# Two feed-forward layers on one core: from one layer after the other to alternating layers, tile by tile

## The edit

Both layers run in one pipeline of 16 steps a tile: steps 0 to 7 are layer 1's pairs of tile n, steps 8 to 15 are layer 2's pairs of tile n-1. Layer 1's result stays on chip in the tile "mid". The inputs of each layer have one buffer. Layer 1's next input is split in step 12, layer 2's in step 1. Mixing is one VectorE operation a step, in steps 13 to 15 and 0 to 10. Four of the eight roundings g_hi of layer 1 are ScalarE's, where it was two. VectorE adds layer 1's y_b twice, to both halves of the partitions. The second layer's weights are prepared in the first eight steps.

```diff
-        xa_hi = sb("xa_hi", [P, 2, TOK], F32R)
-        xa_lo = sb("xa_lo", [P, 2, TOK], F32R)
-        xb = sb("xb", [P, 2, TOK], F32R)
+class Input:
+    def __init__(self, sb, sem, n):
+        self.a_hi = sb(f"xa_hi{n}", [P, TOK], F32R)
+        self.a_lo = sb(f"xa_lo{n}", [P, TOK], F32R)
+        self.b = sb(f"xb{n}", [P, TOK], F32R)
...
-        s1 = Signals(sem, 1, hi_on_act=(6, 7))
-        s2 = Signals(sem, 2, hi_on_act=(), earlier=s1)
+        HI_ON_ACT = (1, 3, 5, 7)
...
+        def mixes_of(n, s):
+            if isinstance(n, int) and n == 0:
+                if s < 5:
+                    first = (0, 2, 4, 6, 8, 10, 12, 13, 14)
+                    return [(1, m) for m in range(first[s + LEAD], first[s + LEAD + 1])]
+                return [(2, s - 5)]
+            if s < 11:
+                return [(plus(n, 1), LEAD + s)] if like(n) + 1 < TILES else []
+            if s >= 13:
+                return [(plus(n, 2), s - 13)] if like(n) + 2 < TILES else []
+            return []
+        def splits_mixed(n, s):
+            return plus(n, 1) if s == (4 if n == 0 else 12) and like(n) + 1 < TILES else None
+        def splits_mid(n, s):
+            if isinstance(n, int) and (n, s) == (TILES - 1, 12):
+                return n
+            return plus(n, -1) if s == 1 and like(n) >= 1 else None
...
+        def run_steps(eng, step):
+            for s in range(-LEAD, PAIRS):
+                step(0, s)
+            for n in range(1, BATCH):
+                for s in range(STEPS):
+                    step(n, s)
+            with eng.Fori(1, TILES // BATCH - 1) as i:
+                for j in range(BATCH):
+                    for s in range(STEPS):
+                        step((i, j), s)
+            for n in range(TILES - BATCH, LAST + 1):
+                for s in steps_of(n):
+                    step(n, s)
...
+            # TensorE: the start of first_product(n, s), r = s % PAIRS
+                if r == 0:
+                    t = n if is_cos(s) else plus(n, -1)
+                    pe.wait_ge(inp.hi_ready, lin(t, 2, 2))
+                    pe.wait_ge(inp.a_lo_ready, lin(t, 1, 1))
+                    pe.wait_ge(inp.b_lo_ready, lin(t, 1, 1))
...
+            # TensorE
+            def step(n, s):
+                ahead = later(n, s, LEAD)
...
+                if ahead:
+                    first_product(*ahead)
...
+                if s >= 0:
+                    second_product(n, s)
+                if turns_output(n, s):
+                    turn_output(n)
+                if turns_input(n, s):
+                    turn_input(plus(n, 2))
...
+            # ScalarE
+            def step(n, s):
+                third, second, first = later(n, s, LEAD), later(n, s, 2), later(n, s, 1)
...
+                if tile_done_before(n, s):
+                    take_sum(*tile_done_before(n, s))
+                if third and is_cos(third[1]):
+                    round_turns(*third)
+                if second and is_cos(second[1]):
+                    fold(*second)
+                if first and hi_on_act(first[1]):
+                    hi_of_g(*first)
+                if second and is_cos(second[1]):
+                    cosine(*second)
+                if third and not is_cos(third[1]):
+                    exponential(*third)
...
+                if splits_mid(n, s) is not None:
+                    hi_of_mid(splits_mid(n, s))
+                if turns_output(n, s):
+                    take_turned(n)
+                if splits_mixed(n, s) is not None:
+                    hi_of_mixed(splits_mixed(n, s))
...
+            # VectorE
+            def take_sum_b(n, s):
+                done = sums_before(n, s)
+                dve.wait_ge(y_b_lo_ready, done + 1)
+                if is_cos(s):
+                    dve.tensor_tensor(mid_b[0:DB, :], acc_b[0:DB, :], y_b_lo, ALU.add)
+                    dve.tensor_tensor(mid_b[DB:P, :], acc_b[0:DB, :], y_b_lo, ALU.add).then_inc(y_b_ready, 1)
...
+            def step(n, s):
+                third, second = later(n, s, LEAD), later(n, s, 2)
...
+                if tile_done_before(n, s):
+                    take_sum_b(*tile_done_before(n, s))
+                if third and is_cos(third[1]):
+                    reduce_turns(*third)
+                if second and is_cos(second[1]):
+                    cosine_g(*second)
+                    if not hi_on_act(second[1]):
+                        hi_of_g(*second)
+                if third and not is_cos(third[1]):
+                    elu_g(*third)
+                    hi_of_g(*third)
+                if splits_mid(n, s) is not None:
+                    lo_of_b(inputs[1], mid_b, splits_mid(n, s))
...
+                for t, m in mixes_of(n, s):
+                    mix(t, m)
+                if splits_mixed(n, s) is not None:
+                    lo_of_b(inputs[0], mixed[:, 1, :], splits_mixed(n, s))
...
+            # GpSimd
+            def lo_of_a(inp, src, t):
+                pool.wait_ge(inp.hi_ready, lin(t, 2, 2))
+                pool.tensor_tensor(inp.a_lo[:], src, inp.a_hi[:].bitcast(F32),
+                                   ALU.subtract).then_inc(inp.a_lo_ready, 1)
...
+            def step(n, s):
+                third, second = later(n, s, LEAD), later(n, s, 2)
+                if second and is_cos(second[1]):
+                    lo_of_g(*second)
+                if third and not is_cos(third[1]):
+                    lo_of_g(*third)
...
+                if splits_mid(n, s) is not None:
+                    lo_of_a(inputs[1], mid_a, splits_mid(n, s))
+                if splits_mixed(n, s) is not None:
+                    lo_of_a(inputs[0], mixed[:, 0, :], splits_mixed(n, s))
```

More of the change, by code:

```diff
@@ L34 @@
 G_BUFS = 4
+PAIRS = 8
+STEPS = 2 * PAIRS
+BATCH = 4
 class Weights:
@@ L143, in mixed_ffn_kernel @@
         past_zero = sem("past_zero")
[L144 to L150, removed]
-        w_hi, w_lo = sem("w_hi"), sem("w_lo")
-        MIX = 2 * TAPS
+        stage_loaded = [sem(f"stage_loaded{s}") for s in range(8)]
+        w_hi, w_lo = sem("w_hi"), sem("w_lo")
@@ new lines, in mixed_ffn_kernel @@
+        x_loaded = [sem(f"x_loaded{s}") for s in range(2)]
+        x_turned, x_taken, mix_step = sem("x_turned"), sem("x_taken"), sem("mix_step")
+        h_ready = sem("h_ready")
+        rounded, reduced, folded, cosine_ready = sem("rounded"), sem("reduced"), sem("folded"), sem("cosine")
+        below, exp_ready = sem("below"), sem("exp_ready")
+        g_ready, g_hi_dve, g_hi_act, g_lo_ready = sem("g_ready"), sem("g_hi_dve"), sem("g_hi_act"), sem("g_lo_ready")
+        g_free = sem("g_free")
@@ new lines, in pair, with in_layer, is_cos, sums_before @@
+        def pair(n, s):
+            if isinstance(n, int) and n == 0:
+                return s
+            if isinstance(n, int) and n == LAST:
+                return lin(n, STEPS, s - STEPS)
+            return lin(n, STEPS, s - PAIRS)
+        def in_layer(n, s):
+            return lin(n, PAIRS, s) if s < PAIRS else lin(n, PAIRS, s - STEPS)
+        def is_cos(s):
+            return s < PAIRS
+        def sums_before(n, s):
+            if isinstance(n, int) and n in (0, LAST):
+                return 0 if n == 0 else 2 * n - 1
+            return lin(n, 2, -1 if is_cos(s) else 0)
@@ new lines, in slot_uses @@
+        def slot_uses():
+            uses = [("in", 0), ("in", 1)] + [("pair", p) for p in range(LEAD)]
+            for n in range(LAST + 1):
+                for s in steps_of(n):
+                    ahead = later(n, s, LEAD)
+                    if ahead:
+                        uses.append(("pair", pair(*ahead)))
+                    if turns_output(n, s):
+                        uses.append(("out", n - 2))
+                    if turns_input(n, s):
+                        uses.append(("in", n + 2))
+            return uses + [("out", TILES - 1)]
@@ new lines, in steps_of, with turns_input, turns_output, slot_of @@
+        def steps_of(n):
+            if isinstance(n, int):
+                return range(PAIRS) if n == 0 else range(PAIRS, STEPS) if n == LAST else range(STEPS)
+            return range(STEPS)
+        def turns_input(n, s):
+            return s == (5 if n == 0 else 11) and like(n) + 2 < TILES
+        def turns_output(n, s):
+            return s == PAIRS and like(n) >= 2
+        uses = slot_uses()
+        place = {use: at for at, use in enumerate(uses)}
+        def slot_of(use):
+            return place[use] % 3
@@ new lines, in slot, with wait_slot @@
+        def slot(n, s):
+            return slot_of(("pair", pair(like(n), s)))
+        def wait_slot(pe, use, n):
+            if place[use] < 3:
+                return
+            kind, number = uses[place[use] - 3]
+            if kind == "pair":
+                per = STEPS
+                done = g_ready
+            else:
+                per = 1
+                done = x_taken if kind == "in" else out_taken
+            times = 3 if kind == "in" else 1
```

(144 more changed lines are left out.)

689 lines of the change are left out of this document (275 added, 414 removed).

## What the kernel has to compute

```python
# mixing: 7 taps over the tokens of a sequence, per head
out = np.einsum('hk,bskhg->bshg', w, x_unf)
x = out.reshape(B * S, D)
# layer 1
h = x @ w_in1;  g = h * np.cos(h);  x = g @ w_out1
# layer 2
h = x @ w_in2;  g = np.where(h > 0.0, h, np.exp(np.minimum(h, 0.0)) - 1.0);  out = g @ w_out2
```

## Where the time went without the edit

| Engine | busy us | share | instructions |
|---|---|---|---|
| TensorE, matmul | 2493.5 | 94% | 10752 |
| VectorE | 1891.6 | 71% | 1808 |
| ScalarE | 1597.5 | 60% | 1739 |
| GpSimd | 1380.7 | 52% | 596 |

### Its profile

One profiled execution on the slowest core, in us unless ns is written; L12 is line 12 of the kernel. 1 busy time (PEld: TensorE's weight loads), 2 busy tenths in 40 slices (PEclk: granted clock), 3 DMA queues, 4 the chain that ended last, 5 costly groups with the idle time before them and its releaser, 6 DMA issues.

```text
span 2661.5 us, 31420 instructions
## 1 busy us (share of the span) xinstructions
PE 2493.5 (94%) x10752; PEld 1967.3 (74%) x10752; DVE 1891.6 (71%) x1808; ACT 1597.5 (60%) x1739; POOL 1380.7 (52%) x596
## 2 busy tenths in 40 slices
PE   5899989898989898989889999999999999999999
PEld 4666667676767676766668888888888888888887
DVE  8999999999999999999986444444444444444443
ACT  4666676666666666767657555555555555555554
POOL 2454545454445445454676555555555555555554
PEclk9999999999999999999999999999999999999999
DMA  3010000000000000000110000000000000000000
GB/s 87 15 28 16 26 18 24 20 22 26 16 28 14 28 14 28 14 28 14 45 53 29 20 22 28 28 20 22 28 28 20 22 28 26 21 22 28 24 17 13
DMA packets 77431, 66.56 MB, mean 25 GB/s; under 512 B 25170, under 2 KB 62034, under 8 KB 77394
## 3 DMA queue, kind: packets, MB, share of 16 engines
q1 hardware_dynamic: 77393, 66.09, 8.7%
HBM read 40.90 MB, written 25.17 MB: 25 GB/s over the span
## 4 chain that ended last, share of the span: by engine, by line
PE 51%; DVE 28%; issue 15%; POOL 3%; ACT 2%; DVEq 1%; DMA 0%; POOLq 0%; ACTq 0%; SPq 0%
PE acc_a L268 14%; DVE mixed L546 13%; PE acc_b L274 10%; DVE g L603 6%; PE slot L249 5%; PE slot L253 5%; PE slot L251 5%; PE slot L250 5%; PE slot L252 5%; DVE phase L592 4%; POOL g_lo L356 3%; DVE xb L309 2%; DVE g_hi L344 1%; PE slot L786 1%; ACT x_t L458 1%
## 5 line engine op out<-in xcount | busy, mean ns | idle before, releaser
L356 POOL TENSOR_TENSOR g_lo<-g,g_hi 128x1024 fp32r<-128x1024 f32 x512 | 1259.4, 2460 | 1250.9 <-DVE g_hi L344 973.3
L847 DVE SCALAR_TENSOR_TENSOR g<-phase,slot 128x1024 f32<-128x1024 f32 x256 | 312.5, 1221 | 673.1 <-ACT phase L821 655.0
L819 ACT ACTIVATE phase<-slot 128x1024 f32<-128x1024 f32 x256 | 263.4, 1029 | 508.2 <-PE slot L253 508.2
L249 PE MATMUL slot<-xa_hi,in_a_hi 128*128 128x512 f32 x1024 | 418.3, 408 | 92.3 <-DVE g L603 86.1
L546 DVE SCALAR_TENSOR_TENSOR mixed<-x_t,taps,mixed 128x512 f32<-128x512 f32 x384 | 503.4, 1333 | 0.0
L485 ACT ACTIVATE phase<-slot 128x1024 f32<-128x1024 f32 x256 | 263.4, 1029 | 353.8 <-PE slot L253 352.0
L250 PE MATMUL slot<-xa_lo,in_a_hi 128*128 128x512 f32 x1024 | 401.6, 392 | 0.0
L251 PE MATMUL slot<-xa_hi,in_a_lo 128*128 128x512 f32 x1024 | 401.4, 392 | 0.0
L252 PE MATMUL slot<-xb,in_b_hi 128*128 128x512 f32 x1024 | 401.0, 392 | 0.0
L253 PE MATMUL slot<-xb,in_b_lo 128*128 128x512 f32 x1024 | 400.8, 391 | 0.0
L344 DVE CAST g_hi<-g 128x1024 fp32r<-128x1024 f32 x448 | 351.0, 784 | 15.4
(11 more groups left out here) (71 smaller groups left out, 2496.3 us busy)
## 6 DMA issues: line engine op xcount, KB each, us to landing
x_raw<-in_x SPq DMA_DIRECT2D x32, 384.0 KB, 3.5
out<-out_t SPq DMA_DIRECT2D x32, 384.0 KB, 2.6
mid<-y_a SPq DMA_DIRECT2D x32, 256.0 KB, 2.0
x_raw<-mid SPq DMA_DIRECT2D x32, 256.0 KB, 2.8
x_raw<-mid SPq DMA_DIRECT2D x64, 128.0 KB, 2.8
x_raw<-in_x SPq DMA_DIRECT2D x32, 128.0 KB, 3.2
mid<-y_b SPq DMA_DIRECT2D x32, 128.0 KB, 2.3
stage<-in_moe_w_out SPq DMA_DIRECT2D x4, 512.0 KB, 4.2
```

The lines of the kernel that those rows point to most:

```text
L249: pe.matmul(dst, lhsT=layer.in_a_hi[:, f], rhs=xa_hi[:, b, :], start=True, stop=False)
L356: pool.tensor_tensor(g_lo[:, c % G_BUFS, :], g[:, c % 2, :], g_hi[:, c % G_BUFS, :].bitcast(F32), ALU.subtract).then_inc(s.g_lo_ready, 1)
```

## Measured

New time over old: 1.110, so slower.

The changed kernel takes 2956.99 us, the median of 4 runs (2955.96 to 2959.46), against 2664.41 us (4 runs, 2664.18 to 2664.71) for the kernel before. The ratio is 1.110, with a 95% interval of 1.1084 to 1.1116: 11% slower.

A forecast was written before the change was run, and what follows sets the result against it. TensorE was taken to set the pace everywhere: 2450 us without waits, plus 198 us waiting for xa_lo at step 13 (2648 us), plus about 60 us of smaller waits, giving 2708 us, range 2640 to 2765.

The forecast's parts named there:

- the main wait: At the start of step 13: TensorE waits for xa_lo, 6.2 us a tile, 32 times, 198 us.
- The clean sum: Whole kernel without waits: 512 steps 2319 us, turning output and input 94 us, head, seam and tail 37 us: 2450 us.
- The wait at step 13: GpSimd makes xa_lo only behind pair 15's g_lo, so TensorE waits 6.2 us a tile, 198 us in all.
- the clock behind the waits: TensorE's clock after its waits: the prediction gave it no term; a wait counted as its own length only.
- The smaller waits: At both layers' first pair, acc_b waits for y_b, about 1.6 us a tile; with late roundings about 60 us.
- late roundings: Layer 1's roundings on ScalarE bring g_lo late by perhaps 0.3 us, within the about 60 us.
- The head: Start of the kernel: counted within some 37 us of head, seam and tail, taken from the kernel before.
- The rivals: Set up after the result, without chances: single input buffers, clock falling by longer load, ScalarE's table loads, VectorE's cosine-step limit.
- The other side: xa_lo takes 1.3 us and the y_b waits vanish: about 2640 us; chance of faster by over 0.2% 0.18.

The follow-up runs named there:

- both waits eased: The changed kernel with the split in step 11, y_b released after the first addition, and step 7's mixing operation moved to step 8: 2595.64 us.

## Review

### Why the prediction was right and wrong

**What it said.** The prediction was 2708 us with a range of 2640 to 2765 and a chance of 0.77 for slower. Measured were 2957 us. The direction and the main wait were right; the time is 249 us too low.

**The main cause.** TensorE stands idle twice a tile, at the starts of steps 13 and 8, and its clock falls to half with each wait: the mean granted clock is 0.916 instead of 0.996. The changed kernel has 204.2 us of idle time of TensorE for xa_lo and 82.0 us for the sum of acc_b, and filling the two waits with matmuls of no use took 157 us off, which the clock had cost. Moving the split of the next input from step 12 to step 11 took 233 us off (2723.5 us); easing the wait at step 8 alone took 132 us off (2824.8 us). With the split one step earlier and first in its engines' queues, and acc_b released after one addition that stands ahead of the cast g_hi, the kernel took 2506.1 us ("the mended version" below), 451 us less than the change, and 6% faster than the kernel before.

**The clean sum, right to 56 us.** From the rows of before (4.53 us a step, the transposes, 37 us of head, seam and tail) the alternation without waits was put at 2450 us. The mended version ran at 2506 us. Its steady part takes 0.2268 us a matmul, 2438 us for all 10752 where the prediction has 2413, and its head and tail 68 us where it has 37. VectorE was indeed no longer the limit: in the steady part of the mended version it is busy 1762 of 2360 us, 75%.

**The wait at step 13, right in cause, and in size by luck.** The prediction was 6.2 us a tile, 198 us, because GpSimd makes xa_lo behind g_lo of pair 15. The trace shows 6.1 us, and with one of 14.8 us at the start of tile 1 they make 204.2 us in 32 times. Two terms were off and cancelled: from the end of pair 15's first product to the end of its g_lo were 7.02 us (1080.35 to 1087.37), not 6.58, and xa_lo took 1.25 us, not 1.74. With the split still in step 12 but first in the three engines' queues, the kernel took 2728.4 us, the same as with the earlier split. So it was the order, not the single buffer and not the step.

**The step that failed: the clock behind the waits, put at nothing.** The prediction says "So TensorE waits 8.3 - 2.1 = 6.2 us a tile, 32 times: 198 us, which no slack recovers. Sum: 2648 us". It counted a wait as its own length only, and took every matmul behind it at the 0.227 us of the undisturbed rows of before. In one tile (1082 to 1157 us) the changed kernel's matmuls behind the wait at step 13 start every 0.43 us until 3.3 us after its end. Behind the wait at step 8 the granted clock is 0.50 for 6.8 us, with TensorE fully busy. By the starts, the ten matmuls of a first product took 3.96 us instead of 2.27 in the one case. In the other the output's transposes and the first product behind them took 2.60 and 4.43 us, together 7.03, where the kernel before took 1.78 and 2.41, together 4.19 (from 1825.06 us). That is 1.7 + 2.8 = 4.5 us a tile, about 140 us in 31 tiles. Over all tiles TensorE is busy 376 us at 0.50, of which half, 188 us, is the most that the clock can have cost. The test for it gave the idle time extra matmuls of no use: 34 more per tile made the kernel 157 us faster (2800.0 us), at a mean clock of 0.991 instead of 0.916. The Trainium skill has this rule ("TensorE: Matmul & The Clock Gate", Part 1, What's actually happening): the slow state is the default, and activity releases the throttle. By that rule, the trace agrees in direction: 0.50 after waits, 1.00 after a stretch of work. Layer 1's waits of TensorE in the kernel before, at most 1.2 us between 600 and 900 us, left the clock at 1.00. But its trace had the sign elsewhere: where layer 1 ends, a wait of 2.25 us is followed by a stretch at 0.50 (a row of the timeline, then one of busy times and clock):

```profile
1297.55 0.53 PE L249 MATMUL slot<-xa_hi,in_a_hi 128*128 128x512 f32 x1 [2.25 <-DVE g L603]
```

```profile
1298.00:1301.00 3.00, 3.00 (x9) 2.33 (x8) 3.00 (x3) 1.54 (x2) 2.33 (x1) 0.50 0.17 44
```

Such a row was a reason to give the clock a term, or at least a place in the range.

**The smaller waits, mis-sized and partly misplaced.** They were put at about 60 us: two waits for the acc_b sum, 1.6 us a tile together, and a little for late roundings. The 23.0 us of before from which they were worked out are idle time of the weight load; the matmuls themselves waited 12.2 us in 30 times, 0.4 us each. Measured: 82.0 us, all of it in the one at step 8 (2.6 us each), none at step 0 (there TensorE waits only for ScalarE's taking of acc_a, 8.4 us in 5 times), and 1.6 us in all for g_lo. The addition at step 8 came 4.2 us after its input was ready, behind a cast and a mixing operation, and was done twice. Casts that met GpSimd's subtraction took 1.65 to 2.69 us, not 0.69; the prediction had reckoned with the mixing operation, not with that.

**The head, left out.** The 37 us of head and tail were carried over from before. In the first 120 us the changed kernel did 255 matmuls, the kernel before 339, at 0.227 us each some 19 us less progress: at the start of tile 1 TensorE waits 14.8 us for xa_lo, while GpSimd also prepares layer 2's weights. The mended version has this too (258 matmuls).

**The balance.** The mended version without the two waits is 56 us above the clean sum. The waits for xa_lo, less the 14.8 us that are in the head, are 189 us where 198 were predicted; those for acc_b are 82 us where the smaller waits were put at 60. The clock, put at nothing, cost 157 us by the test with extra matmuls. This makes 2506 + 189 + 82 + 157 = 2934 of the 2957 us measured. Of the 23 us left, some 10 are the 0.17 us that the profile's idle times lack at each of 62 waits (1088.64 less 1082.41, where the last matmuls' successor would have started, is 6.23 us; the row has 6.06). 13 us are not accounted for. So the clock is by far the largest part of the 249 us by which the prediction was too low.

**The rivals.** ScalarE's table loads at the turns between the layers, 62 of 1.28 us, cost nothing: with a sine in the exponential's place, and so without them, the mended version took 2505.9 us instead of 2506.1. Two roundings on ScalarE instead of four made 2507.0 us. Both were tried on the mended version, not on the changed kernel itself.

**The other side.** The way to faster, at 2640 us, supposed that xa_lo takes 1.3 us, which it did, and that the waits for acc_b vanish because VectorE catches up during the long wait. At step 0 that was so. At step 8, eleven steps after the long wait, it was not.

### What to carry to other kernels

When two stages are woven into one queue, look at each small operation that the next stage's first matmul needs (a split, the release of an accumulator) and at what stands ahead of it in its engine's queue: put it ahead of work whose result is wanted only three steps later. Here four such moves turned 11% slower into 6% faster, without any less work. And count a wait of TensorE of the lengths met here (2.6 and 6.1 us) as its length plus the slow stretch that comes with it, which cost half as much again (157 us on 271 us). Whether the clock is to blame can be tested by filling the idle time with extra matmuls: if the kernel gets faster with more work, it is.

### What the runs showed of the hardware that was not expected

Waits of 2.6 to 2.8 us were enough for the clock to fall, in each of 30 tiles, but it fell late. In one tile, where the matmuls started again at 1148.82 us, the granted clock was still 1.00 for 1.2 us more, and then 0.50 for 6.8 us of full work; over the tiles it fell between 0.5 us before and 2.1 us after the end of the wait. In the longer waits (6.1 to 6.3 us) it fell 1.4 to 4.3 us before their end, so a part of the slow stretch, which was 6.8 us long here too, passed in idleness. So the shorter waits lost more to the clock than the longer ones: TensorE was busy for 243 us at 0.50 behind the waits at step 8, and for 133 us behind those at step 13.

Shorter waits did it at times. Those of 1.1 to 1.4 us at step 8 (both waits eased) were followed by a slow stretch in 5 of 30 tiles, and the mean clock was 0.988. In the kernel before, waits of 2.25 us (to 1297.55 us) and 1.84 us (to 1310.33 us) were followed by one, and a wait of 2.83 us (to 1347.34 us) was not. The length of the last wait alone does not decide it.

VectorE's cast of 128x1024 took 0.69 us alone, and up to 2.90 us when GpSimd was subtracting: at 1137.15 us it began 0.26 us after GpSimd's operation and ended at 1139.84, 0.55 us after that one's end (1139.29). The one at 1145.16 us ended at 1146.81, again 0.55 us after GpSimd's operation (1146.26). The Trainium skill says that the port pair the two share is held for a whole instruction and that the loser waits ("SBUF — State Buffer", SBUF: two separate sides). The trace agrees: the cast's 0.69 us nearly all come after GpSimd is done.
